# Start-up of a fused attention and two-MLP kernel: coefficients spread by a product, guards as biases, weight splits placed chunk by chunk, eight spare products

**Trace summary.** How to read it: one execution, slowest core, us unless ns; L and a number is a source line. 1 busy time by engine, 2 the same in 40 slices (tenths; PEclk the granted TensorE clock), 3 DMA queues, 4 the chain that set the end, 5 groups by cost and what they waited for, 6 DMA issues and landing times.

```text
span 1229.8 us, 19453 instructions
## 1 busy us (share of the span) xinstructions
PE 1194.0 (97%) x6734; PEld 1165.9 (95%) x6734; DVE 1077.1 (88%) x1378; ACT 881.7 (72%) x1260; POOL 251.3 (20%) x144
## 2 busy tenths in 40 slices
PE   8888699999999999999999999999999999999998
PEld 7655699999999999999999999999999999999998
DVE  7689899999898999999899989989899999989842
ACT  6677676778686777778677777767677777768632
POOL 0133321212121212122122121212122121212110
PEclk9999999999999999999999999999999999999999
DMA  9902000000000000000000000000000000000000
GB/s 319 317 17 77 1 1 14 13 13 13 13 13 12 0 13 13 13 13 13 13 13 0 13 13 13 13 13 13 13 0 13 13 13 13 13 0 13 1 14 13
DMA packets 16148, 33.82 MB, mean 27 GB/s; under 512 B 1792, under 2 KB 6400, under 8 KB 16128
## 3 DMA queue, kind: packets, MB, share of 16 engines
q1 hardware_dynamic: 14832, 32.51, 7.7%
q10 hardware_dynamic: 1296, 1.05, 0.3%
HBM read 27.40 MB, written 6.16 MB: 27 GB/s over the span
## 4 chain that ended last, share of the span: by engine, by line
PE 91%; DVE 4%; ACT 2%; issue 1%; DMA 1%; POOL 0%; SPq 0%; ACTq 0%; DVEq 0%; POOLq 0%
PE ps L657 17%; PE ps L655 17%; PE ps L656 17%; PE ps L726 7%; PE ps L727 7%; PE ps L728 7%; PE ps L760 5%; PE ps L762 5%; PE ps L761 5%; PE ps L688 2%; DMA before<-in_moe_w_out 1%; ACT work L447 1%; DVE work L581 1%; DVE work L614 1%; DVE work L638 1%
## 5 line engine op out<-in xcount | busy, mean ns | idle before, releaser
L355 POOL TENSOR_TENSOR g_parts<-work,g_parts 128x752 fp32r<-128x752 f32 x120 | 218.7, 1822 | 819.3 <-ACT g_parts L461 819.3
L447 ACT ACTIVATE work<-ps,neg_a 128x752 f32<-128x752 f32 x128 | 125.4, 980 | 149.8 <-PE ps L657 87.9
L655 PE MATMUL ps<-v_hi,m_hi 128*128 128x376 f32 x512 | 173.2, 338 | 18.5 <-DVE m_lo L507 7.1
L657 PE MATMUL ps<-v_hi,m_lo 128*128 128x376 f32 x512 | 173.0, 338 | 0.0
L656 PE MATMUL ps<-v_lo,m_hi 128*128 128x376 f32 x512 | 171.8, 336 | 0.0
L726 PE MATMUL ps<-g_parts,w_hi 128*128 128x376 f32 x480 | 160.6, 334 | 0.0
L727 PE MATMUL ps<-g_parts,w_hi 128*128 128x376 f32 x480 | 160.0, 333 | 0.0
L728 PE MATMUL ps<-g_parts,w_lo 128*128 128x376 f32 x480 | 159.4, 332 | 0.0
L614 DVE TENSOR_TENSOR work<-work,ps 128x752 f32<-128x752 f32 x128 | 119.6, 935 | 43.9 <-ACT work L450 41.9
L483 ACT ACTIVATE work<-work,consts 128x752 f32<-128x752 int32 x128 | 117.6, 919 | 50.4 <-DVE work L638 50.4
L569 DVE TENSOR_TENSOR work<-work,ps 128x376 f32<-128x376 f32 x192 | 103.8, 541 | 52.7 <-PE ps L657 39.9
(11 more groups left out here) (100 smaller groups left out, 2839.1 us busy)
## 6 DMA issues: line engine op xcount, KB each, us to landing
work<-in_v SPq DMA_DIRECT2D x16, 376.0 KB, 3.0
out<-work SPq DMA_DIRECT2D x16, 376.0 KB, 2.3
kq<-in_k SPq DMA_DIRECT2D x9, 512.0 KB, 4.8
kq<-in_q SPq DMA_DIRECT2D x9, 512.0 KB, 5.9
before<-in_moe_w_out SPq DMA_DIRECT2D x5, 512.0 KB, 7.7
before<-in_moe_w_in SPq DMA_DIRECT2D x8, 256.0 KB, 7.6
before<-in_moe_w_gate SPq DMA_DIRECT2D x2, 512.0 KB, 10.0
before<-in_moe_w_val SPq DMA_DIRECT2D x2, 512.0 KB, 6.9
```

Of the source, the lines that this page charges most:

```text
L355: nc.gpsimd.tensor_tensor(g_lo[n], g[n], as_f32(g_hi[n]), ALU.subtract).then_inc(g_lo_ready, 1)
L447: nc.scalar.activation(poly[n], ps_h, ACT.Identity, scale=neg_a[:, 3:4], bias=neg_a[:, 2:3])
L655: nc.tensor.matmul(dst, l_hi, r_hi, start=(n == 0), stop=False)
L657: last = nc.tensor.matmul(dst, l_lo, r_hi, start=False, stop=(n == len(parts) - 1))
```

**Timings so far.**

| | us |
|---|---|
| median of 3 runs | 1231.52 (1231.31 to 1232.96) |
| the profiled execution | 1231.63 |
| its span in the profile | 1229.8 |

**Computes.**

```python
qn = q / (np.linalg.norm(q, axis=1, keepdims=True) + 1e-06)      # over the 6016 tokens
kn = k / (np.linalg.norm(k, axis=1, keepdims=True) + 1e-06)
s = kn.transpose(0, 2, 1) @ qn / tau                             # 256 x 256
a = np.exp(s - s.max(-1, keepdims=True))
a /= a.sum(-1, keepdims=True) + 1e-09
x = v @ a                                                        # 6016 x 256
h = x @ w_in                                                     # 6016 x 2048
g = (a0 + a1*h + a2*h**2 + a3*h**3) / (1 + |b0|*|h| + |b1|*h**2 + 1e-6)
y = g @ w_out                                                    # 6016 x 256
out = (sigmoid(y @ w_gate) * (y @ w_val)) @ w_out2               # 6016 x 256
```

**Change tried.**

- The coefficients are loaded to one partition by SP, behind chunk 7, and spread by a product of a row of ones with them (into PSUM), which PE does ahead of chunk 9. DVE reads them from PSUM and forms -a, |b|, -tau and -1e-6 tau.
- The guard on q's norm is added by ACT as a bias of an Identity; that on k's is folded into one Identity with scale -tau, so that the reciprocal is already -1/(tau (norm + 1e-6)). The guard on the row sums is an ACT Identity too. DVE keeps only the reciprocals.
- ACT loads the table of the root ahead of v's split. Weight chunks 0 and 1 are copied before the roots, 2 after the exp table's load, 3 after the first tiles of M, 4 to 11 in the slots of block 0, 12 in slot 0 of block 1. POOL begins after v's low part, does three chunks at once, and the others in slots 0 to 9.
- PE's slot 3 of block 1 waits for ten low parts, slot 4 for all; ACT's `g_hi` waits for eleven, and for all in slot 3.
- PE does eight products of 128 x 128 whose result nobody reads, between the last chunk of k and q and the transposes.

```diff
-    W1_LO_FIRST, COEF_AFTER = 2, 7
+    EARLY_HI, EARLY_LO, COEF_AFTER = 4, 3, 7
+    COEF_SPREAD_BEFORE = 9
+    SPARE_PRODUCTS = 8
...
@@ SP, loads of k and q
+                if n == COEF_AFTER:
+                    for c0, src, w0 in ((0, coef_a, 4), (4, coef_b, 2), (6, tau, 1)):
+                        sp.dma_start(coef[0:1, c0:c0 + w0],
+                                     src.rearrange("(o c) -> o c", o=1)).then_inc(coef_in, 16)
...
@@ POOL
-            for n in range(W1_LO_FIRST):
+            pool.wait_ge(v_lo_ready, 1)
+            for n in range(EARLY_LO):
                 weights_lo(n)
...
-                    if isinstance(i, int) and i * PAIRS + j < len(chunks) - W1_LO_FIRST:
+                    if isinstance(i, int) and i * PAIRS + j < len(chunks) - EARLY_LO:
                         pool.wait_ge(h_read, now + 1)
-                        weights_lo(W1_LO_FIRST + now)
+                        weights_lo(EARLY_LO + now)
...
@@ ACT, start-up
-                if n == COEF_AFTER:
-                    for c0, src, w0 in ((0, coef_a, 4), (4, coef_b, 2), (6, tau, 1)):
-                        act.dma_start(coef[:, c0:c0 + w0], src.partition_broadcast(P)).then_inc(coef_in, 16)
-            split_v(0)
-            for n in range(W1_CHUNKS - 1):
-                weights_hi(n)
             act.wait_ge(consts_ready, 1)
             nc.scalar.activation(consts[:, 2:3], consts[:, 1:2], ACT.Sqrt, scale=-1.0)
+            split_v(0)
+            for n in range(2):
+                weights_hi(n)
             act.wait_ge(norms_summed, 1)
-            nc.scalar.activation(q_inv, ps_qnorm, ACT.Sqrt).then_inc(norms_rooted, 1)
-            nc.scalar.activation(k_norm, ps_knorm, ACT.Sqrt).then_inc(norms_rooted, 1)
-            weights_hi(W1_CHUNKS - 1)
+            nc.scalar.activation(q_inv, ps_qnorm, ACT.Sqrt).then_inc(norms_squared, 1)
+            nc.scalar.activation(k_norm, ps_knorm, ACT.Sqrt).then_inc(norms_squared, 1)
+            act.wait_ge(norms_squared, 1)
+            nc.scalar.activation(q_inv, q_inv, ACT.Identity, bias=norm_guard).then_inc(norms_rooted, 1)
+            act.wait_ge(norms_squared, 2)
+            act.wait_ge(coefs_ready, 1)
+            nc.scalar.activation(k_norm, k_norm, ACT.Identity, scale=neg_tau,
+                                 bias=neg_tau_guard).then_inc(norms_rooted, 1)
             nc.scalar.activation(consts[:, 3:4], consts[:, 1:2], ACT.Exp)
+            weights_hi(2)
...
+            act.wait_ge(exps_ready, CC)
+            nc.scalar.activation(row_sum, row_sum, ACT.Identity, bias=sum_guard).then_inc(sums_guarded, 1)
             nc.scalar.activation(consts[:, 2:3], consts[:, 1:2], ACT.Sigmoid)
...
-            weights_hi(W1_CHUNKS)
-            act.wait_ge(coefs_ready, 1)
+            weights_hi(3)
@@ ACT, slots
                         if is_block(i, 1):
                             act.wait_ge(y_added, PAIRS)
-                            act.wait_ge(w_lo_ready, len(chunks))
+                            act.wait_ge(w_lo_ready, len(chunks) - 2)
...
+                    if is_block(i, 1) and j == 3:
+                        act.wait_ge(w_lo_ready, len(chunks))
...
-                    if is_block(i, 0):
-                        weights_hi(W1_CHUNKS + j + 1)
+                    if isinstance(i, int) and i * PAIRS + j < len(chunks) - EARLY_HI:
+                        weights_hi(EARLY_HI + now)
@@ DVE
             dve.wait_ge(norms_rooted, 1)
-            link(nc.vector.tensor_scalar(q_inv, q_inv, 1e-6, None, ALU.add))
             link(nc.vector.reciprocal(q_inv, q_inv))
             dve.wait_ge(norms_rooted, 2)
-            link(nc.vector.tensor_scalar(k_norm, k_norm, 1e-6, None, ALU.add))
             link(nc.vector.reciprocal(k_inv, k_norm))
-            link(nc.vector.tensor_scalar(k_inv, k_inv, tau_inv, None, ALU.mult))
...
-            dve.wait_ge(exps_ready, CC)
-            link(nc.vector.tensor_scalar(row_sum, row_sum, 1e-9, None, ALU.add))
+            dve.wait_ge(sums_guarded, 1)
@@ PE
+                if n == COEF_SPREAD_BEFORE:
+                    pe.wait_ge(consts_ready, 1)
+                    pe.wait_ge(coef_in, 48)
+                    nc.tensor.matmul(ps_coef, ones[0:1, :], coef[0:1, 0:7], start=True,
+                                     stop=True).then_inc(coef_spread, 1)
...
             pe.wait_ge(ident_ready, 1)
+            for _ in range(SPARE_PRODUCTS):
+                nc.tensor.matmul(ps_spare, ident[:], ones[:], start=True, stop=True)
...
                     if is_block(i, 1) and j == 3:
+                        pe.wait_ge(w_lo_ready, len(chunks) - T2 // 4)
+                    if is_block(i, 1) and j == 4:
                         pe.wait_ge(w_lo_ready, len(chunks))
```

More of the change, by code:

```diff
@@ L154, in attention_rational_gated_kernel @@
         small = sb("small", [P, 16])
-        k_norm, k_inv, tau_inv = small[:, 0:2], small[:, 2:4], small[:, 4:5]
+        k_norm, k_inv = small[:, 0:2], small[:, 2:4]
+        neg_tau, neg_tau_guard = small[:, 4:5], small[:, 5:6]
         neg_min, row_sum, row_inv = small[:, 6:8], small[:, 8:10], small[:, 10:12]
-        consts = sb("consts", [P, 4])
+        consts = sb("consts", [P, 6])
         c_seed, c_square = consts[:, 0:1], consts[:, 1:2]
+        norm_guard, sum_guard = consts[:, 4:5], consts[:, 5:6]
         ps = ctx.enter_context(nc.psum_tensor("ps", [P, 8, BANK], F32))
@@ L166, in attention_rational_gated_kernel @@
         ps_knorm, ps_qnorm = ps[:, 2, 0:CC], ps[:, 3, 0:C]
+        ps_coef = ps[:, 4, 0:7]
+        ps_spare = ps[:, 5, 0:P]
         M_BANKS = (2, 3, 6, 7)
         ps_attt = [ps[:, 6 + c, 0:C].rearrange("p (a b) -> p a b", a=CC) for c in range(CC)]
-        coef_in, ident0, ident_ready = sem("coef_in"), sem("ident0"), sem("ident_ready")
+        coef_in, coef_spread = sem("coef_in"), sem("coef_spread")
+        ident0, ident_ready = sem("ident0"), sem("ident_ready")
+        norms_squared, sums_guarded = sem("norms_squared"), sem("sums_guarded")
         consts_ready, coefs_ready = sem("consts_ready"), sem("coefs_ready")
@@ L329, in _ @@
             nc.gpsimd.memset(consts[:, 3:4], 0.0).then_inc(g_lo_ready, PAIRS)
+            nc.gpsimd.memset(norm_guard, 1e-6)
+            nc.gpsimd.memset(sum_guard, 1e-9)
             nc.gpsimd.memset(ones[:], 1.0).then_inc(consts_ready, 1)
@@ L519, in constants @@
             def constants():
-                dve.wait_ge(coef_in, 48)
-                link(nc.vector.tensor_scalar(neg_a[:], coef[:, 0:4], -1.0, None, ALU.mult))
-                link(nc.vector.tensor_scalar(abs_b[:], coef[:, 4:6], -1.0, None, ALU.mult))
-                nc.vector.tensor_tensor(abs_b[:], abs_b[:], coef[:, 4:6], ALU.max).then_inc(coefs_ready, 1)
-                link(nc.vector.reciprocal(tau_inv, coef[:, 6:7]))
-                link(nc.vector.tensor_scalar(tau_inv, tau_inv, -1.0, None, ALU.mult))
+                dve.wait_ge(coef_spread, 1)
+                nc.vector.tensor_scalar(neg_a[:], ps_coef[:, 0:4], -1.0, None, ALU.mult)
+                link(nc.vector.tensor_scalar(abs_b[:], ps_coef[:, 4:6], -1.0, None, ALU.mult))
+                nc.vector.tensor_tensor(abs_b[:], abs_b[:], ps_coef[:, 4:6], ALU.max)
+                link(nc.vector.tensor_scalar(neg_tau, ps_coef[:, 6:7], -1.0, None, ALU.mult))
+                nc.vector.tensor_scalar(neg_tau_guard, neg_tau, 1e-6, None, ALU.mult).then_inc(coefs_ready, 1)
             nc.vector.memset(k_acc, 0.0).then_inc(summed, 1)
@@ L534, in _ @@
                                             ALU.add).then_inc(summed, 1)
-                if n == COEF_AFTER + 2:
+                if n == COEF_SPREAD_BEFORE:
                     constants()
```

**Effect.** Faster: a run takes 0.6% less time than it did.

The changed kernel takes 1225.44 us (median of 5, 1225.21 to 1225.95), the kernel before in the same comparison 1232.44 (the forecast went from 1231.52): a ratio of 0.994, 95% interval 0.9927 to 0.9953. The profiled execution took 1225.4 us with a span of 1223.6; 1229.8 - 1223.6 = 6.2 us of span are to be explained.

The account below looks back on a forecast made before the run. PE's own products bound the loop, so only the way to it could shorten: 2.78 + 1.27 + 0 + 1.1 = 5.15 us off 1231.63 gives 1226.5, forecast 1226.4 us from the median 1231.52; range 1223.6 to 1229.3.

Parts of the forecast that it names:

- What bounds the kernel: In the loop only PE's own products set the time; the change can only bring forward when PE stops waiting.
- Rival 4: Loop: DVE starts further behind, PE waits once per block, paid 14 times; slower above 0.55 us each; chance 0.03.
- Coefficients: Ahead of chunk 9: the spreading product is paid in full on PE, 0.2 us, bounds 0.1 and 0.25.
- Norms to exponentials: Earlier root, ACT's Identity and fewer small operations start the scores 2.78 us earlier, the coefficients' 0.2 already taken off.
- Rival 1: Reciprocals beside POOL: DVE's reciprocal waits for POOL's subtractions, 0.75 to 3.15 us lost, time 1227.2 to 1230.8; chance 0.15.
- The forecast's doubt: At q's guard: were DVE's addition a third as long, 0.2 us of the 2.78 would be missing.
- Exponentials to the first hidden product: Spare products keep PE's full clock ahead of block 0: 4.82 us instead of 6.09, 1.27 gained.
- Block 0: Same work in each slot with chunk numbers shifted by one: costed at nothing.
- the bound for the clock: Block 0: PE's clock dip may vanish or another may come, 0.7 us each way.
- Block 1: PE's 1.18 us wait for ACT goes, less 0.1 at slot 3: 1.1 us gained, bounds nothing and 2.4.
- slots 1 and 2 are 0.5 us later: Block 1: the twelfth weight copy, 1.06 us on ACT in slot 0, delays slots 1 and 2 by 0.5 us.

Follow-up runs that it names:

- e6: The changed kernel with the coefficients loaded to 128 partitions by ACT's three transfers, as before, and no spreading product: 1226.64 us, ratio 0.995.
- e2: The kernel before with twenty spare products between the last chunk of k and q and the transposes: 1231.33 us, ratio 0.9995.
- e11: The kernel before with spare products in all long idle stretches of PE, ahead of the transposes and in blocks 0 and 1: 1229.57 us, ratio 0.9986.
- e5: The changed kernel with weight chunk 2's copy and the root's table load put back ahead of the roots on ACT: 1229.61 us, ratio 0.9974.
- e3: The changed kernel with q's guard added by DVE again instead of ACT's Identity, POOL as in the change: 1225.72 us, ratio 0.9943.
- e4: As e3, and POOL begins its subtractions only when both halves of the scores are ready: 1225.92 us, ratio 0.9951.
- e1: The changed kernel without its eight spare products: 1226.3 us, ratio 0.9951.
- e9: The changed kernel with more spare products in every long idle stretch of PE in blocks 0 and 1: 1223.21 us, ratio 0.9921.
- e10: As e9, with chunk 4 copied ahead of block 0, e4's guard and POOL order, and the coefficients' product behind the norms: 1222.59 us, ratio 0.9916.
- e7: The changed kernel with weight chunk 4 copied ahead of block 0, so no copy is left in block 1: 1225.87 us, ratio 0.9942.
- e8: The changed kernel with 18 more spare products behind slot 2's hidden products of block 1: 1224.92 us, ratio 0.9935.
- e12: The changed kernel without POOL's wait for v's low part: 1225.68 us, ratio 0.9944.

**Why the prediction was right, point by point.**

- **What bounds the kernel.** Right. PE is busy for all of 810 us in the loop, and the gain is a shorter way to it. From slot 4 of block 1 to the last output's issue it takes 1076.01 us before and 1075.97 after. Rival 4, a wait in each loop block, did not come.
- **Coefficients, +0.2 (0.1 to 0.25).** The step failed in its size: 0.51 us (e6). Why it is more than the 0.18 for a product with one column in the earlier trace rows no run shows. The 0.34 that came back at the end was not foreseen at all. The two leave +0.17, by chance what was forecast.
- **Start of the norms.** The 0.52 us gained in spite of that is mostly an earlier start of PE in that execution. SP's issue of chunk 8 came at 10.89 us in the profile before and at 9.81 after, but at 9.88 in e2, the kernel before too. There the earlier norms (44.59) gave nothing: the root stood at 48.50, in e11 at 48.53, against 48.56. In the changed kernel, and in the nine experiments with its order there, the root follows 1.07 or 1.08 us behind the norms. So before, an early start was lost in ACT's copy; now it is passed on. The prediction had missed this. So the cut at the norms depends on the start: from there to the exponential the order before takes 8.08 us in its profile, but 8.71 in e2 and 8.74 in e11.
- **Norms to exponentials, 2.98 without the coefficients.** Right: 3.08, between these two executions. Root, Identity, reciprocal and scores each came within 0.1 us of their forecast distances (1.08, 0.96, 1.99 us). e5 shows the copy and the table load together as the cause of the root's part, e3 and e4 price the guard. Rival 1 (the reciprocal held by POOL) is dead: 1.75 us beside POOL and without it. The forecast's doubt, that DVE might be quicker than ACT, was right only with POOL silent.
- **Exponentials to the first hidden product, 1.27.** Right: 1.34, with a granted clock of 1.00. e1 shows 0.97 of it as the spare products' own; 0.37 are there without them, with the shorter idle time.
- **Block 0, nothing.** 0.34 gained, inside the bound for the clock. At full clock (e9, e10) it takes 57.52 us, with a dip between 57.82 (after the change) and 58.89 (e7). The bound of 0.7 us each way held for this difference; e7 is 0.73 above the kernel before.
- **Block 1, 1.1.** The step that failed is "slots 1 and 2 are 0.5 us later". Slot 2 came 16.00 us behind the block's start instead of 14.51, and slot 3 23.00 instead of 21.84, 1.16 later, since the clock fell on slot 1's products; e7's comparison of stretches puts 0.5 on the copy only where the clock is up, and 1.0 on the clock. In e3 to e6 and e8, where the clock fell in slot 0 as before, slot 3 comes 22.01 or 22.02 us behind the block's start, 0.18 later than before; 0.1 was forecast. So the copy's price was right, and what the sum lacked is the fall of the clock on slot 1. The gain behind slot 3 was larger than forecast, 1.70 instead of 1.18 us: the wait for the sigmoid went, and the twelve products were slow for a shorter time. Net 0.54. That the kernel lands near 1226.4 all the same is luck: the start and the end gave what this step lost.

Open: what decides where in block 1 the clock falls. Of the eleven profiles without spare products in its first two slots, six have it in slot 0 (the kernel before, e3 to e6, e8) and five in slot 1 (after the change, e1, e2, e7, e12; in e1 behind the hidden products, where it cost 0.1). Both places occur with both orders, so it isn't shown that the change moved it. Open too: what POOL's order and the split waits are worth each; that they took PE's 5.01 us for POOL and 1.18 for ACT away is read from the two traces, with e11 beside them.

**What to carry to other kernels.**

Ask of each term ahead of a steady loop whether what is gained reaches the loop: e2 gained 1.5 us and lost it in slot 1 of block 1, where the clock fell. An operation on ScalarE ahead of a critical one is worth moving only if no transfer holds the next operation in its place. Where PE idles 2 to 3 us between bursts, fill the gaps with spare products, but first remove the wait that would take over.

**What the runs showed of the hardware.**

- A DVE addition with a scalar waited until POOL's running subtraction was over (1.19 us in e3, 0.29 without it in e4); a reciprocal beside POOL did not (1.75 in both).
- The granted clock fell from 2.4 to 1.2 GHz behind as little as 2.11 us without work (e1), after PE had been busy for 40 us; M's six products then took 4.45 us instead of 2.76.
- A product with one partition and seven columns, which the profile shows with 0.38 us, held an unbroken stream of products up for 0.51 us (nine profiles).
- With three transfers that write each value to 128 partitions, on ACT's queue, the kernel ended 0.34 us later behind its last output, 1.2 ms after them (four profiles against ten). What happens in that time no row shows.
